# Direct copies for the second half's exponents' rows, and weight pieces one group later

### Which function is being tuned?

```python
# mixer, for each step t of 768 (batch 4, 8 heads, head_dim 40)
m_new = np.maximum(f_gate[:, :, t] + m, i_gate[:, :, t])
f_stab = np.exp(f_gate[:, :, t] + m - m_new)
i_stab = np.exp(i_gate[:, :, t] - m_new)
C = f_stab * C + i_stab * einsum('bhd,bhe->bhde', vt, kt)
n = f_stab * n + i_stab * kt
y[:, :, t] = sigmoid(o_gate[:, :, t]) * (C @ qt) / max(abs(n @ qt), 1.0)
# experts: 3072 tokens of 320, 8 experts with 384 tokens each, chosen greedily by x @ w_gate
h = np.maximum(x[mask] @ w1[e], 0.0)          # 320 -> 1024
out[mask] = h @ w2[e]                         # 1024 -> 320
# last layer: w_in 320 x 2048, w_out 2048 x 320
h = x @ w_in
g = np.where(h > 0.0, h, np.exp(np.minimum(h, 0.0)) - 1.0)
return g @ w_out
```

### What does the change do?

The rows of tiles 3 to 5 of the first batch are copied straight from `parts` too, by SyncE and ScalarE; `part_rows` is still written, but first read for the second batch. Piece i of `w_in` is fetched at the start of group i + 1 in place of group i; piece 0 is split behind tile 6's copy of x, pieces 1 to 6 at the last tile of the next group, and piece 7 behind the last tile's work. TensorE's first unread products of the experts wait for two pieces in place of eight.

```diff
--- before.py
+++ after.py
@@ -185,7 +185,7 @@
 
         LOADS = 2 * 16
         EXPONENTS = 4 * 16
-        FIRST_EXPONENTS = 6 * 16
+        FIRST_EXPONENTS = 6 * 16, 8 * 16
 
         HALVES = [slice(par * DP, (par + 1) * DP) for par in range(2)]
 
@@ -225,17 +225,17 @@
         def three_beside(g, u):
             return u == RING - 1 and g >= RING
 
-        def first_columns(eng, j, done):
+        def first_columns(eng, half, j, done):
             for par in range(2):
                 row = par * DP + j * NP
-                eng.dma_start(exp_l[0][row:row + NP, :].bitcast(F32),
-                              parts[par:H:2, 2 + j, 0:SPAN].bitcast(F32)).then_inc(done, 16)
-
-        def first_rows(eng, j):
+                eng.dma_start(exp_l[half][row:row + NP, :].bitcast(F32),
+                              parts[par:H:2, 2 + j, half * SPAN:(half + 1) * SPAN].bitcast(F32)).then_inc(done, 16)
+
+        def first_rows(eng, half, j):
             for par in range(2):
                 row = par * DP + H + j
-                eng.dma_start(exp_r[0][row:row + 1, :, :].bitcast(F32),
-                              parts[par:H:2, j, 0:SPAN].bitcast(F32)).then_inc(exp_in[0], 16)
+                eng.dma_start(exp_r[half][row:row + 1, :, :].bitcast(F32),
+                              parts[par:H:2, j, half * SPAN:(half + 1) * SPAN].bitcast(F32)).then_inc(exp_in[half], 16)
 
         @block.sync
         def _(sp):
@@ -273,9 +273,9 @@
             load_rows(0, 1, 1)
             sp.wait_ge(exp_const, 2)
             sp.wait_ge(parts_hi, 1)
-            first_rows(sp, 0)
+            first_rows(sp, 0, 0)
             sp.wait_ge(parts_hi, 2)
-            first_columns(sp, 0, exp_in[0])
+            first_columns(sp, 0, 0, exp_in[0])
             load_out_gates(0, 1, 1)
             sp.wait_ge(values_zero, 3)
             load_values(0, 1, 1)
@@ -287,9 +287,6 @@
                     sp.wait_ge(pieces.ok, i)
                 pieces.fetch_up(sp, 0, lambda r, c: w_in[r, c], i)
 
-            weights(0)
-            sp.wait_ge(rows_step, ALL_ROWS)
-            sp.dma_start(part_rows.rearrange("j r t -> r j t"), parts[:].bitcast(F32)).then_inc(parts_out, 16)
 
             def next_rows(g):
 
@@ -316,8 +313,16 @@
                     next_rows(g)
                 if g == 0:
                     sp.wait_ge(exp_const, 4)
+                    sp.wait_ge(parts_hi, 3)
+                    first_rows(sp, 1, 0)
+                    sp.wait_ge(parts_hi, 4)
+                    first_columns(sp, 1, 0, exp_in[1])
+                    sp.wait_ge(rows_step, ALL_ROWS)
+                    first_columns(sp, 1, 1, exp_in[1])
+                    sp.dma_start(part_rows.rearrange("j r t -> r j t"), parts[:].bitcast(F32)).then_inc(parts_out, 16)
+                elif g == RING - 1:
                     sp.wait_ge(parts_out, 16)
-                    load_exponents(0, 1)
+                    next_exponents(g)
                 elif g % RING == RING - 1 and g // RING + 2 < G // RING:
                     next_exponents(g)
                 if g > 1:
@@ -325,7 +330,8 @@
                 if 0 < g <= G - RING:
                     next_values(g - 1)
                 if g % RING == 0 and g > 0:
-                    weights(g // RING)
+                    weights(g // RING - 1)
+            weights(G // RING - 1)
             for g in range(G - 2, G):
                 finished(g)
             for u in range(RING):
@@ -362,12 +368,16 @@
                 nc.gpsimd.memset(xt[u][:, DM:3 * P], 0.0).then_inc(pads_ok, 1)
             pool.wait_ge(exp_const, 2)
             pool.wait_ge(rows_step, C_LO)
-            first_columns(pool, 1, columns_in)
+            first_columns(pool, 0, 1, columns_in)
             pool.wait_ge(wg_zero, 1)
             for n, (a, w) in enumerate(XK):
                 nc.gpsimd.dma_start(wg[0:w, n, 0:E], w_gate[a:a + w, :]).then_inc(wg_in, 16)
 
             pool.wait_ge(cols_step, 3)
+
+            def split(i):
+                pool.wait_ge(pieces.hi_ok, i + 1)
+                pieces.split_lo(True, i, 0, W_in).then_inc(pieces.ok, 1)
 
             def body(b, c):
 
@@ -391,15 +401,16 @@
                     nc.gpsimd.tensor_tensor(C_kept[:, :, :, :].rearrange("p n r d -> p n (r d)"),
                                             C[:, :, :, :].rearrange("p n r d -> p n (r d)"),
                                             spread(carry, g, NP, 2 * VP), ALU.mult).then_inc(kept_ok, 1)
-                if u == RING - 1:
-
-                    pool.wait_ge(pieces.hi_ok, i + 1)
-                    pieces.split_lo(True, i, 0, W_in).then_inc(pieces.ok, 1)
+                if three_beside(g, u) and g > 2 * RING:
+                    split(i - 1)
+                if g == 2 * RING:
+                    split(0)
                 if b == 0 and c == 2:
                     tables.early_by_gpsimd()
 
             tiles(pool, body)
             tables.by_gpsimd(pool)
+            split(G // RING - 1)
 
         @block.vector
         def _(dve):
@@ -617,9 +628,13 @@
             high_parts(0)
             column_constants(1)
             act.wait_ge(rows_step, A_LO)
-            first_rows(act, 1)
+            first_rows(act, 0, 1)
             out_gate(0, 0, 0)
             by_token(0)
+
+            def split(i):
+                act.wait_ge(pieces.stage_in[0], i * UPS + UPS)
+                pieces.split_hi(True, i, 0, W_in).then_inc(pieces.hi_ok, 1)
 
             def transposed(g, u):
 
@@ -633,6 +648,9 @@
                 g, u, i = tile_of(b, c)
                 if g >= 2:
                     out_gate(g, u, i)
+                if g == 2:
+                    act.wait_ge(rows_step, ALL_ROWS)
+                    first_rows(act, 1, 1)
                 if three_beside(g, u):
                     act.wait_ge(three_pe, i)
                     nc.scalar.copy(by_expert[0:RING * SLOT, :], pG[0:RING * SLOT, :]).then_inc(three_ok, 1)
@@ -647,18 +665,19 @@
                     act.wait_ge(e_pe, g * 2 + par + 1)
                     nc.scalar.activation(W[u][:, par], pE[par], ACT.Exp).then_inc(w_ok, 1)
                 next_out_gates(g, u)
-                if u == RING - 1:
-
-                    act.wait_ge(pieces.stage_in[0], i * UPS + UPS)
-                    pieces.split_hi(True, i, 0, W_in).then_inc(pieces.hi_ok, 1)
+                if three_beside(g, u) and g > 2 * RING:
+                    split(i - 1)
                 if g >= 2:
                     transposed(g - 2, (u - 2) % RING)
+                if g == 2 * RING:
+                    split(0)
                 if b == 0 and c == 1:
                     by_token(1)
 
             tiles(act, body)
             for g in (G - 2, G - 1):
                 transposed(g, g % RING)
+            split(G // RING - 1)
 
         @block.tensor
         def _(pe):
@@ -712,7 +731,7 @@
                 g, u, i = tile_of(b, c)
                 half, at = c // RING, slice(c % RING * P, (c % RING + 1) * P)
                 if c % RING == 0:
-                    pe.wait_ge(exp_in[half], b * EXPONENTS + (EXPONENTS if half else FIRST_EXPONENTS))
+                    pe.wait_ge(exp_in[half], b * EXPONENTS + FIRST_EXPONENTS[half])
                 if g < 1:
                     pe.wait_ge(columns_in, 32)
                 for par, rows in enumerate(HALVES):
@@ -2094,7 +2113,7 @@
             spin(2, pX)
             count_thresholds(k, q)
 
-        pe.wait_ge(piece_ok, PI)
+        pe.wait_ge(piece_ok, 2)
         spin(SPIN_KEYS)
         for q in range(1, ROUNDS + 1):
             if q in FOLDED:
```

### What did one profiled run look like?

How to read it: one execution, slowest core, us unless ns; L and a number is a source line. 1 busy time by engine, 2 the same in 40 slices (tenths; PEclk the granted TensorE clock), 3 DMA queues, 4 the chain that set the end, 5 groups by cost and what they waited for, 6 DMA issues and landing times.

```text
span 792.4 us, 18425 instructions
## 1 busy us (share of the span) xinstructions
PE 761.1 (96%) x6783; PEld 699.6 (88%) x6783; DVE 523.2 (66%) x1430; ACT 470.1 (59%) x1010; POOL 393.7 (50%) x468
## 2 busy tenths in 40 slices
PE   9899999999999999999999999999999999999995
PEld 8777777778789898999999899989999999999894
DVE  8679898778687678647765866586577656441431
ACT  7466665324277628763884588277728853892673
POOL 7456656544227525660655176336525660773233
PEclk9899999999999999999999999999999999999998
DMA  9999999144103121211221122202121111221000
GB/s 126 174 196 192 181 174 177 60 127 125 56 26 89 51 72 43 65 55 51 62 61 62 35 67 65 73 26 64 51 72 50 57 59 48 72 58 36 1 1 25
DMA packets 137777, 61.17 MB, mean 77 GB/s; under 512 B 104472, under 2 KB 135960, under 8 KB 137688
## 3 DMA queue, kind: packets, MB, share of 16 engines
q1 hardware_dynamic: 113368, 48.66, 26.5%
q0 software_dynamic: 2464, 7.89, 3.1%
q10 hardware_dynamic: 21856, 3.45, 3.0%
HBM read 51.67 MB, written 8.26 MB: 76 GB/s over the span
## 4 chain that ended last, share of the span: by engine, by line
PE 66%; ACT 6%; DVE 4%; issue 2%; POOL 1%; DMA 1%; ACTq 0%; SPq 0%; POOLq 0%
PE bank L1968 7%; PE bank L2063 7%; PE bank L1969 7%; PE bank L1975 7%; PE bank L2065 6%; PE bank L2064 6%; PE bank L1977 3%; PE bank L1976 3%; PE bank L2021 3%; PE bank L2023 3%; PE bank L2022 3%; PE bank L1901 2%; PE bank L2009 2%; PE bank L2006 1%; ACT unit L1821 1%
## 5 line engine op out<-in xcount | busy, mean ns | idle before, releaser
L1360 POOL TENSOR_TENSOR gl_lo<-unit,gl_hi 128x384 fp32r<-128x384 f32 x128 | 130.4, 1019 | 267.3 <-ACT gl_hi L1837 267.2
L2063 PE MATMUL bank<-Wo_hi,gl_hi 128*128 128x320 f32 x384 | 124.7, 325 | 0.6 <-POOL gl_lo L1360 0.6
L2065 PE MATMUL bank<-Wo_hi,gl_lo 128*128 128x320 f32 x384 | 118.6, 309 | 0.0
L2064 PE MATMUL bank<-Wo_lo,gl_hi 128*128 128x320 f32 x384 | 118.4, 308 | 0.0
L1801 ACT ACTIVATE hid_hi<-bank 128x384 fp32r<-128x384 f32 x64 | 31.4, 491 | 129.7 <-PE bank L1977 129.7
L1635 DVE SCALAR_TENSOR_TENSOR unit<-bank,unit 128x384 f32<-128x384 f32 x104 | 57.8, 556 | 73.7 <-ACT bank L1830 73.7
L1818 ACT ACTIVATE unit<-bank 128x384 f32<-128x384 f32 x128 | 62.2, 486 | 49.2 <-PE bank L1977 39.9
L1968 PE MATMUL bank<-x_hi,Wi_hi 128*128 128x384 f32 x224 | 80.2, 358 | 2.4 <-DVE unit L1638 1.6
L1969 PE MATMUL bank<-x_hi,Wi_lo 128*128 128x384 f32 x224 | 75.7, 338 | 0.0
L2063 PEld LDWEIGHTS bank<-Wo_hi,gl_hi 128*128 128x128 f32 x384 | 72.5, 189 | 3.1 <-POOL gl_lo L1360 3.1
L1638 DVE TENSOR_TENSOR unit<-unit,bank 128x384 f32<-128x384 f32 x128 | 70.9, 554 | 4.4
(11 more groups left out here) (303 smaller groups left out, 2044.7 us busy)
## 6 DMA issues: line engine op xcount, KB each, us to landing
stage<-in_moe_w_dram SPq DMA_DIRECT2D x32, 320.0 KB, 2.9
stage<-in_moe_w_dram SPq DMA_DIRECT2D x32, 256.0 KB, 2.6
stage<-in_moe_w_dram SPq DMA_DIRECT2D x96, 64.0 KB, 2.4
k_in<-in_k_dram SPq DMA_DIRECT2D x24, 160.0 KB, 4.4
q_in<-in_q_dram SPq DMA_DIRECT2D x24, 160.0 KB, 4.7
v_in<-in_v_dram SPq DMA_DIRECT2D x24, 160.0 KB, 4.1
x_rows<-xt SPq DMA_DIRECT2D x24, 160.0 KB, 3.6
o_in<-in_o_gate_dram ACTq DMA_DIRECT2D x21, 160.0 KB, 4.3
```

What stands on the lines that cost most here:

```text
L1360: nc.gpsimd.tensor_tensor(gl_lo[:, b, :], ex[:, b, :], gl_hi[:, b, :].bitcast(F32), ALU.subtract).then_inc(gl_ok, 1)
L2063: nc.tensor.matmul(acc[j][:, 0:DM], gl_hi[:, f % RG, t_], Wo_hi[:, f, :], start=(f == 0), stop=False)
L2064: nc.tensor.matmul(acc[j][:, 0:DM], gl_hi[:, f % RG, t_], Wo_lo[:, f, :], start=False, stop=False)
L2065: return nc.tensor.matmul(acc[j][:, 0:DM], gl_lo[:, f % RG, t_], Wo_hi[:, f, :], start=False, stop=(f == NF2 - 1))
```

### What were the times without the change?

| what | value |
|---|---|
| time, median of 3 runs | 795.14 us (793.32 to 795.95) |
| the profiled execution's own time | 794.11 us |
| its span in the profile | 792.4 us |
| TensorE busy (PE) | 761.1 us, 96% |
| VectorE, ScalarE, GpSimd busy | 66%, 59%, 50% |
| mean granted TensorE clock | 0.991 |

### Faster or slower?

Run time stayed within half a per cent, up by 0.26%.

The changed kernel takes 796.91 us (median of 19 runs, 795.02 to 799.02) against 794.75 us for the kernel before in the same series (793.14 to 796.47): ratio 1.0026, 95% interval [1.0018, 1.0035]. It is slower by 2.2 us.

The account below looks back on a forecast made before the run. TensorE was taken to bound the mixer, but for one gap, and the rest. 5.5 us gained at tile 3 less 1.9 us lost at the meeting gave 3.6 us: 791.5 us, range 789.2 to 795.0.

Parts of the forecast that it names:

- The gap before tile 3: Mixer, before tile 3: TensorE's 2.76 us idle plus 3.2 us from half clock, counted as 5.5 us, would go.
- Everything behind it moves up, as TensorE bounds the rest: After tile 3: all later work starts earlier, so the 5.5 us less 1.9 us leaves 3.6 us gained.
- Spreading the pieces one group later costs little inside the mixer: Mixer tiles: fetching and splitting `w_in` pieces a group later costs little there; no figure was given.
- the 5 us of SyncE's issuing that went away at 15.4 us: Early mixer, 15.4 to 20.4 us: SyncE no longer issues the first weight piece, so direct copies land before 25.6.
- The last piece behind the last tile, which holds the meeting: Between mixer and experts: GpSimd's last split ends near 153.1, experts start near 153.8, not 151.93; 1.9 us lost.
- The wait of the unread products for two pieces only: Experts' start: the shorter wait gains nothing, because these products stand behind the meeting of all engines.
- The way to the other side: Clock falls at the meeting, about 3 us more, and direct copies come 1.5 us late: 796 us; chance of slower 0.07.

Follow-up runs that it names:

- the pieces caught up: Against the changed kernel, pieces 5, 6 and 7 of `w_in` fetched from tiles 17, 19, 21 and split at tiles 19, 21, 23; ratio 1.0012 to the kernel before.

### Why was the prediction wrong?

Forecast were 3.6 us of gain (791.5 us) out of 5.5 us won at tile 3 and 1.9 us lost where the mixer ends. Measured were 2.2 us of loss, ratio 1.0026 [1.0018, 1.0035]. The main cause is that the whole gain at tile 3 was given back at tile 8, by a wait of 5.65 us in ScalarE for a weight piece whose fetch was still issued at the old time; the loss at the mixer's end stayed.

- **The gap before tile 3: right.** The forecast was that copying the rows directly, without the round trip through HBM, would take away 2.76 us of idling and the half clock behind it, 5.5 us in all. The gap shrank to 0.45 us, the clock stayed at 1.00, and tile 4 started 5.52 us earlier (30.50 against 36.02).

- **"Everything behind it moves up, as TensorE bounds the rest": this step failed.** At tile 8 ScalarE, in its fixed order, has the split of a weight piece ahead of the copy of x for which TensorE waits; so it had before the change, too. TensorE now reached that tile some 5 us earlier, but SyncE issued the fetch for it at 54.43 us, and before the change at 54.12. ScalarE waited 5.65 us where it had waited 0.93, TensorE stood idle 4.20 us and then ran at a granted clock of 0.50, and tile 9 took 11.29 us in place of 5.64: 5.65 us lost (that this equals ScalarE's wait is chance), and tile 10 started 0.47 us later than before the change. Two runs show that this is it. With the splits moved to the next tile, behind the copy, tile 10 started 6.30 us earlier than in the changed kernel and the ratio to the kernel before was 0.9983 [0.9964, 1.0002] in place of 1.0026. With the direct copies taken out and the pieces left one group later, the gap at tile 3 came back (2.88 us), the wait at tile 8 was only 0.75 us, and the ratio was 1.0031 [1.0015, 1.0047], within the noise that of the changed kernel: as the program stood, the direct copies were worth nothing that the runs can show. The Trainium skill ("TensorE: Matmul & The Clock Gate", section "Architectural detail: the array is 16× 32×32, not 1× 128×128") states that ScalarE's queue is strictly first in, first out. The trace agrees: the copy of x ran at 61.58 us, behind the split, although TensorE's columns for it were done near 56.0 us.

- **"Spreading the pieces one group later costs little inside the mixer": right.** At tile 8 the place of the fetch and that of the split are those of before, with another piece. In the run with late pieces and no direct copies tile 23 started at 137.19 us, against 137.42 before the change.

- **Why SyncE was not earlier.** The prediction took the 5 us of SyncE's issuing that went away at 15.4 us as a help, and the rest of the mixer as bound by TensorE alone. But SyncE hardly pauses there: of the 59.8 us between 15.2 and 75 us its issues took 55.0 us before and 56.4 us after (durations in its timeline, cut at both ends). Up to 38 us the change freed 4.9 us for the first piece, 1.4 us for four loads of exponents and a pause of 1.4 us; the six direct copies took 3.87 us of it to issue (19.70 to 23.62, though each moves 6 KB), and the same loads of k, q and v took 2.5 us more, besides 1.3 us more for the load of v in front of them. So the weight fetch behind tile 3's loads was issued at 38.04 us, against 38.05 before, and TensorE ran ahead of a stream that did not move. The DMA engines' mean share was 1.04 before and 1.08 after in the same 59.8 us, so the longer issues may be waits for transfers ahead of them; whether SyncE's issuing or the transfers set the pace was not separated. Even without the wait at tile 8 the stream had a say: with the splits moved, the lead of 5.83 us at tile 10 was 3.55 us at tile 23, with waits of 0.91, 0.41 and 0.84 us for q and v.

- **The last piece behind the last tile, which holds the meeting: right in kind and size.** Forecast were 1.9 us, with GpSimd ending near 153.1 and the experts starting near 153.8, counted from where the mixer ended before. GpSimd ended at 153.12 and the experts started at 153.89; that the times themselves agree is due to the lost lead, as tile 23 started only 0.18 us off. With the last piece left out the stretch from tile 23 to the experts was 14.54 us, against 16.29 with it and 14.51 before: 1.75 us. In the timed runs 1.1 us came back (ratio 1.0012 against 1.0026), with intervals wide enough for both figures; the 1.75 us are shown by the profile. With both losses removed, the splits a tile later and the last piece left out, the ratio was 0.9974 [0.9958, 0.9989]: the gain that the forecast counted on is there, 2.1 us of it, once neither stands in its way.

- **The wait of the unread products for two pieces only: right, no gain.** They began 0.04 us after GpSimd's first work behind the meeting (153.89 and 153.85), so the meeting held them and not the count of pieces.

- **The way to the other side** was named as a fall of the clock at the meeting together with late direct copies, 796 us. The time came close, by luck, as the mechanism was another: in this profile the clock stayed at 1.00 at the meeting (after 2.07 us of idling), and the copies were late by 0.45 us only. In two other kernels the clock did fall there, after 2.07 and 2.08 us, and cost 1.3 us on the 14 unread products, not 3.

How far the changed kernel was behind the one before (minus: ahead), from the profiles: -5.52 us at the start of tile 4, -5.18 at tile 9, +0.47 at tile 10, +0.18 at tile 23 (137.60 against 137.42), +1.96 at the experts' start, +2.1 at the end of the span.

### What carries over to other kernels?

A stall that is taken away at one place moves the engine up against whatever comes at a fixed time behind it; before counting the gain, ask of each transfer that follows whether its issuing queue moves too, by adding up what that queue's issues take. In the order of an engine that serves the bottleneck engine and also waits for a transfer, look at which comes first: here a split ahead of a small copy made one tile 5.65 us longer, and moving it behind the copy and a tile later brought back 3.4 us of the time. And work moved "to the end" of a stage, where all engines meet, lengthens the stage if it ends after the rest, however idle the engine is that does it: here by 1.75 us.

### What did the runs show that was not expected?

- The same idle time at the meeting ended in different clocks. After 2.07 us idle the changed kernel's 14 products ran at 1.00 and took 2.70 us; after 2.08 us the kernel with moved splits fell to 0.50 and they took 4.00 us, and the kernel without direct copies (2.07 us idle) fell as well, to 0.57 in the mean of 153 to 157 us. With moved splits the fall came only when TensorE had been at work again for most of a microsecond: work began at 150.79, the clock was 1.00 up to 151.5, 0.75 in the next half microsecond and 0.50 from 152.0. What else decides was not tried.
- In the first expert TensorE waits for one comparison of VectorE 0.2 us in some profiles and 1.2 us in others. It was 0.2 before, in the changed kernel, with the splits moved and with the last piece left out; it was 1.2 with the pieces caught up, without direct copies and with both losses removed. The first row here is that of the kernel with both removed, the second that of before, in the view of TensorE's waits (total us, times, longest us):

```profile
PE bank L1932 <- DVE cmp L1462: 1.2, 1, 1.2
```

```profile
PE bank L1913 <- DVE cmp L1443: 0.2, 1, 0.2
```

  It moves single spans by 1 us, half of what this change did, and it follows neither the earlier nor the later start of the experts. Why it comes is open; here starts at fixed points of the timeline were a better measure than the span of one execution.
